# A spectral mixing layer with a two-layer network behind it: the inverse step of a pair one slot later, x split two slots ahead, stores of the first stage issued by ScalarE, three row buffers and three-term sums in the head

## The chip, the cores and the metric

One core of one Trainium2 chip runs the whole program. The metric is the device time of one execution in microseconds (us): before the change the median of 3 runs is 1566.15 us (1563.96 to 1566.46).

## The reference

```python
def _attn_ref(x, w_r, w_i, b_r, b_i):            # x: (4, 3008, 256)
    X = np.fft.rfft(x, axis=1)
    Xr, Xi = (X.real.astype(np.float32), X.imag.astype(np.float32))
    Yr = Xr @ w_r - Xi @ w_i + b_r
    Yi = Xr @ w_i + Xi @ w_r + b_i
    lam = 0.01
    Yr = np.sign(Yr) * np.maximum(np.abs(Yr) - lam, 0.0)
    Yi = np.sign(Yi) * np.maximum(np.abs(Yi) - lam, 0.0)
    y = np.fft.irfft(Yr.astype(np.float64) + 1j * Yi, n=x.shape[1], axis=1)
    return y.astype(np.float32)

def _moe_ref(x, w_in, w_out, alpha):             # x: (12032, 256), w_in: (256, 2048)
    h = x @ w_in
    g = np.maximum(h, 0.0) + alpha * np.minimum(h, 0.0)
    return (g @ w_out).astype(np.float32)
```

The output of the first function, laid out as 12032 rows of 256, is the input of the second.

## The kernel before

Each number of a product is kept as a high and a low part (names ending in _hi and _lo), and a product is three matmuls: high times high, high times low, low times high. A split is a copy to the high part on one engine and a subtraction (the "rest") for the low part on another. Where the low part of the moving operand stands beside its high part in memory, one matmul over both and a second for the low stationary part are used instead (a two-matmul form); VectorE then adds the two halves (y_part, spec_part) before the low part is written.

The Fourier transform of length 3008 = 94 x 32 is done in two stages. Stage one (`forward1`, unit s, 16 units per batch, two columns of 32 each) multiplies x by a 94-point matrix; ScalarE copies the result to `staging` (`copy_fwd`), and SP stores it to a scratch in DRAM (`store_fwd`). Stage two works on 24 pairs p per batch, read back from that scratch: `forward2` (32-point transform with twiddles, tile work_ps or h_ps), split of the spectrum (spec_hi on ScalarE, spec_lo on VectorE, and the POOL's negated copy `negate`), `mixing` with the weights (12 matmuls), bias on VectorE, `find_above` on ScalarE and `shrink` on VectorE (the soft threshold), the split of that (shr_hi on ScalarE, shr_lo on VectorE), `inverse2` (3 matmuls), `copy_inv` on ScalarE and `store_inv` on SP to a second scratch. The last stage reads row pairs v of the second scratch (`load_back`), splits them (back_hi, back_lo), and `inverse1` (unit u, two per row pair) makes 188 columns of y, split to y_hi and y_lo.

The network then runs over 24 tiles f of 502 or 500 columns, six per batch, each in 16 steps m. One (f, m) is a slot here. In each slot TensorE runs, in this order: the hidden product (6 matmuls into h_ps), forward1, forward2, inverse2, mixing, inverse1 where the slot has them, and the output product of the slot two before (6 matmuls into out_ps). ScalarE makes the negative part and g_hi, VectorE g_raw and g_lo. At m = 1 VectorE also transposes the output of the tile before (`turn`). Batch 0 goes through all stages ahead of the first tile (the head: 16 units of stage one, the 24 pairs in a software pipeline over k, five units of stage one of batch 1, then six units of inverse1); batches 1 to 3 are mixed into the tiles of the batch before, and the last six tiles run alone.

Nothing plans the order at run time. Each engine has its own list written out by the same loops over f and m, and runs it strictly in order; semaphores tie the lists together. `s_unit`, `p_unit`, `i_unit` and `i_bpair` (lines 58 to 89) say which unit falls in a slot. `p_unit(f, m, after)` gives the pair whose first slot was `after` slots ago; pairs start in slots 22, 24, 26, 28, 31, ... of the 96 of a batch. The engine lists ask for offsets 0 (forward2), 1 (mixing, bias, find_above), 2 (shrink and its split), 3 (inverse2 and copy_inv), and 4 (store_inv); negative offsets prepare a pair ahead. The splits of x ask for `s_unit(f, m + 1)`. Where the list of an engine waits, everything behind it waits too; on SP that holds for loads and stores of all stages alike. In the first tile (f = 0) the weights of the network still arrive in chunks: `load_ffw` waits until the chunk two before has been split.

There are two buffers for back_raw, back_hi, back_lo, x_hi, x_lo, shrunk and shr_hi, three for staging and inv_sb, four for x_raw and pair_raw.

Of the kernel before, what the change touches and what calls it, by code (L numbers as in the profile page):

```python
# [57 lines left out]
def s_unit(f, m):  # L58

    at = f % 6 * STEPS + m - 1  # L60
    s = S_HEAD * (f // 6 + 1) + at
    return s if f < TILES - 6 and 0 <= at < S_HEAD and s >= S_EARLY else None
# [28 lines left out]
def mixer_kernel(nc, x, w_r, w_i, b_r, b_i, w_in, w_out, alpha, dft, idft, twiddles, out):  # L91
    with ExitStack() as ctx:
# [77 lines left out]
        inv_stored = [sem(f"inv_stored_{k}") for k in range(3)]  # L170
        back_loaded = [sem(f"back_loaded_{k}") for k in range(2)]
        ffw_loaded = [sem(f"ffw_loaded_{k}") for k in range(2)]
        out_stored = [sem(f"out_stored_{k}") for k in range(2)]
# [22 lines left out]
        def i_views(u):  # L196
            ps = i_bank(u).rearrange("p (b w a) -> p b w a", b=2, w=2)
            return ps[:, :, 0, :], ps[:, :, 1, :]

        def y_place(y, u):  # L200
            at = u // 2 % 8 * 2 * NA
            return y[:, u % 2, at:at + 2 * NA].rearrange("p (b a) -> p b a", b=2)
# [14 lines left out]
        def store_out(eng, f, n):  # L217
# [6 lines left out]
                         ).then_inc(out_stored[f % 2], 16)  # L224

        @block.sync
        def _(sp):
            def load_x(s):
# [5 lines left out]
                for low, high in ((0, 80), (80, NA)):  # L234
                    sp.dma_start(x_raw[low:high, s % X_RING, :].rearrange("a (b d) -> a b d", b=2),
                                 x_v[low:high, g, b:b + 2, :]).then_inc(x_loaded[s % X_RING], 16)

            def store_fwd(s):
                g, b = divmod(2 * s, NB)
                sp.wait_ge(fwd_copied, s + 1)  # L240
                sp.dma_start(fwd_dram[g, :, b:b + 2, :],
                             staging[:, s % 3, :].rearrange("r (b d) -> r b d", b=2)).then_inc(fwd_stored[s % 3], 16)

# [24 lines left out]
            def load_back(v):  # L268
                g, b = divmod(2 * v, NB)
                if v >= 2:  # L270
                    sp.wait_ge(back_lo_done, v - 1)
                if b < 6:
                    for k in range(3):
                        sp.wait_ge(inv_stored[k], 16 * GROUPS * (g + 1))
                sp.dma_start(back_raw[:, v % 2, :].rearrange("r (b d) -> r b d", b=2),
                             inv_dram[g, :, b:b + 2, :]).then_inc(back_loaded[v % 2], 16)

# [19 lines left out]
            for s in range(S_HEAD):  # L297
                if s + X_RING < S_HEAD:
                    load_x(s + X_RING)
                store_fwd(s)  # L300
                if s == 1:
                    sp.dma_start(idft_raw[:, :], idft).then_inc(idft_loaded, 16)
                if s in (4, 6):
                    c = s // 2 - 2
                    sp.dma_start(mixw_raw[:, c, :, :], (w_r, w_i)[c].rearrange("(h p) e -> p h e", h=DH)
                                 ).then_inc(mixw_loaded, 16)
                if s == 8:
                    for c, v in enumerate((b_r, b_i)):
# [11 lines left out]
            for k in range(-1, PAIRS + 2):  # L320
# [10 lines left out]
                if 0 <= k - 2 < PAIRS:  # L331
                    store_inv(k - 2)
            store_fwd(S_HEAD)
            store_fwd(S_HEAD + 1)
            load_back(0)
            load_back(1)
            store_fwd(S_HEAD + 2)
            load_back(2)
            for s in range(S_HEAD + 3, S_EARLY):
                store_fwd(s)  # L340
            for s in range(S_HEAD + 1, S_EARLY):
                load_x(s + X_RING)

            for f in range(TILES):
                for m in range(STEPS):
                    if f == 0 and m % 2 == 0:
                        load_ffw(m // 2 + 4)
                    if f >= 1 and 4 <= m < 10:
# [3 lines left out]
                    if s is not None:  # L352
                        store_fwd(s)
                        load_x(s + X_RING)
# [4 lines left out]
                    if p is not None:  # L359
                        if p % PAIRS + 4 < PAIRS:  # L360
                            load_pair(p + 4)
                        if p % 3 == 0:
                            load_table(p // 3 + 2)
                    p = p_unit(f, m, 4)
                    if p is not None:
# [13 lines left out]
        def _(pe):  # L379
# [75 lines left out]
            def inverse1(u):  # L455
# [11 lines left out]
                for b in range(2):  # L467
                    d = slice(b * DIM + h * P, b * DIM + (h + 1) * P)
                    both = i_bank(u)[:, b * 2 * NA:(b + 1) * 2 * NA]
                    pe.matmul(both, back_hi[:, v % 2, d], parts, start=True, stop=False, skip_group_check=True)  # L470
                    mm = pe.matmul(both[:, 0:NA], back_lo[:, v % 2, d], parts[:, 0:NA], start=False, stop=True,  # L471
                                   skip_group_check=True)
# [55 lines left out]
            for f in range(TILES):  # L528
                for m in range(STEPS):
# [5 lines left out]
                    if p is not None:  # L535
                        forward2(p)
                    p = p_unit(f, m, 3)
                    if p is not None:
# [14 lines left out]
        def _(act):  # L553
# [51 lines left out]
            def split_back(v):  # L605
                act.wait_ge(back_loaded[v % 2], 16 * (v // 2 + 1))
                if v >= 2:
                    act.wait_ge(back_mm, 2 * v - 2)
                act.activation(back_hi[:, v % 2, :], back_raw[:, v % 2, :], ACT.Copy).then_inc(back_hi_done, 1)  # L609

# [32 lines left out]
            for s in range(S_HEAD):  # L643
                copy_fwd(s)
                if s == 3:
                    act.wait_ge(idft_loaded, 16)
                    act.activation(idft_parts[:, 0, :], idft_raw[:, :], ACT.Copy).then_inc(hi_const, 1)
# [24 lines left out]
            for n in range(S_LATE):  # L672
                copy_fwd(S_HEAD + n)
                if n == S_LATE - 2:
                    split_back(0)
# [8 lines left out]
            for f in range(TILES):  # L684
                for m in range(STEPS):
# [11 lines left out]
                    if u is not None:  # L697
                        split_y(u)
                    p = p_unit(f, m, 3)
                    if p is not None:  # L700
# [24 lines left out]
        def _(dve):  # L725
# [48 lines left out]
            def rest_y(u):  # L774
# [3 lines left out]
                if u >= 1:  # L778
                    dve.wait_ge(y_lo_done, u)
                rest(part, ps, y_place(y_hi, u)).then_inc(y_part_done, 1)  # L780
                dve.wait_ge(y_part_done, u + 1)
                dve.tensor_tensor(y_place(y_lo, u), part, more, ALU.add).then_inc(y_lo_done, 1)  # L782
# [38 lines left out]
            def rest_back(v):  # L821
                dve.wait_ge(back_hi_done, v + 1)
                rest(back_lo[:, v % 2, :], back_raw[:, v % 2, :], back_hi[:, v % 2, :]).then_inc(back_lo_done, 1)

# [55 lines left out]
            for f in range(TILES):  # L880
                for m in range(STEPS):
# [4 lines left out]
                    if f >= 1 and m == LAG - 1:  # L886
                        turn(f - 1, 0)
                        turn(f - 1, 1)
                    if s_unit(f, m + 1) is not None:
                        split_x(s_unit(f, m + 1), False)  # L890
                    p = p_unit(f, m, 0)
# [24 lines left out]
        def _(pool):  # L916
# [22 lines left out]
            def rest_back(v):  # L939
                pool.wait_ge(back_hi_done, v + 1)  # L940
                rest(back_lo[:, v % 2, :], back_raw[:, v % 2, :], back_hi[:, v % 2, :]).then_inc(back_lo_done, 1)

# [18 lines left out]
            for f in range(TILES):  # L961
                for m in range(STEPS):
                    p = p_unit(f, m, 0)
                    if p is not None:
                        negate(p)
                    if s_unit(f, m + 1) is not None:
                        rest_x(s_unit(f, m + 1))
                    v = i_bpair(f, m - 2)
# [72 lines left out]
```

## Time and profile before

| | |
|---|---|
| median of 3 runs | 1566.15 us (1563.96 to 1566.46) |
| the profiled execution, its own time | 1566.38 us |
| its span | 1564.6 us |
| TensorE busy | 1438.9 us, 92% |
| VectorE busy | 905.3 us, 58% |
| ScalarE busy | 742.9 us, 47% |
| POOL busy | 273.8 us, 17% |
| mean granted clock of TensorE | 0.983 |

The span runs from the first to the last instruction that the profiler recorded. Busy times of one engine are a share of that span. PE is TensorE's matmuls, PEld its weight loads, DVE is VectorE, ACT is ScalarE, POOL is GpSimd, SPq and ACTq are DMAs issued by SyncE and ScalarE. A line number of 382 is that of the helper `product`, so there the tile names tell the step. The granted clock is 1.00 at 2.4 GHz and 0.50 at 1.2 GHz.

### The profile page before, as it was taken

The numbers are of one execution on the slowest core, as the hardware profiler recorded it, in microseconds if no ns is written. First come the engines' busy times: TensorE is split into PE (matmuls) and PEld (weight loads), VectorE is DVE, ScalarE is ACT, GpSimd is POOL, SyncE is SP. The second block draws the span as 40 slices with busy tenths as digits, with TensorE's granted clock in tenths as the row PEclk, the third lists the DMA queues.
The fourth block names the chain that finished last, engine by engine and source line by source line (L and its number), as shares of the span: only waits on it lengthen the run. The fifth ranks groups of instructions, "written<-read, shape, count | busy, mean of one in ns | idle before, by whom it ended". The sixth has DMA issues, their size and how long they took to land.

```text
span 1564.6 us, 21911 instructions
## 1 busy us (share of the span) xinstructions
PE 1438.9 (92%) x7184; PEld 1192.5 (76%) x7184; DVE 905.3 (58%) x1794; ACT 742.9 (47%) x1680; POOL 273.8 (17%) x275
## 2 busy tenths in 40 slices
PE   6988998889899998988989999888998999999998
PEld 3976777777778777777777877777777888888886
DVE  5765565665655556556665555656656555555554
ACT  3764454455444444444544444454454444444443
POOL 1422421111101331121110032111111010010100
PEclk9987999999999999999999999999999999999999
DMA  6652421122101341212111043121211100111100
GB/s 201 188 157 86 134 70 51 48 56 58 47 19 29 102 113 47 57 47 63 50 45 29 16 119 90 39 56 50 67 36 29 36 19 16 24 29 29 19 14 14
DMA packets 162765, 93.94 MB, mean 60 GB/s; under 512 B 110940, under 2 KB 140252, under 8 KB 162652
## 3 DMA queue, kind: packets, MB, share of 16 engines
q1 hardware_dynamic: 160558, 92.28, 22.1%
q8 instruction: 58, 0.95, 0.3%
q10 hardware_dynamic: 2094, 0.26, 0.1%
q14 instruction: 55, 0.45, 0.1%
HBM read 55.00 MB, written 37.49 MB: 59 GB/s over the span
## 4 chain that ended last, share of the span: by engine, by line
PE 70%; DVE 14%; ACT 5%; issue 5%; POOL 3%; DMA 2%; SPq 1%; DVEq 0%; ACTq 0%; POOLq 0%
PE out_ps L382 28%; PE h_ps L382 27%; PE work_ps L382 12%; DVE g_lo L727 3%; ACT negpart L623 3%; DVE g_raw L791 3%; POOL x_lo L918 2%; DVE shrunk L767 2%; PE work_ps L470 2%; ACT shr_hi L597 1%; DVE shr_lo L727 1%; DVE turned L838 1%; DVE spec_part L727 1%; PE work_ps L471 1%; DMA back_raw<-inv_scratch 1%
## 5 line engine op out<-in xcount | busy, mean ns | idle before, releaser
L791 DVE SCALAR_TENSOR_TENSOR g_raw<-negpart,keep,h_ps 128x502 f32<-128x502 f32 (+1 forms) x384 | 282.5, 736 | 511.0 <-ACT negpart L623 507.3
L623 ACT ACTIVATE negpart<-h_ps 128x502 f32<-128x502 f32 (+1 forms) x384 | 225.5, 587 | 492.4 <-PE h_ps L382 491.9
L382 PE MATMUL out_ps<-g_hi,wout_hi 128*128 128x502 f32 (+1 forms) x768 | 313.0, 408 | 5.1 <-DVE g_lo L727 3.7
L382 PE MATMUL h_ps<-y_hi,win_hi 128*128 128x502 f32 (+1 forms) x768 | 301.9, 393 | 1.2 <-DVE y_lo L782 1.2
L382 PE MATMUL out_ps<-g_hi,wout_lo 128*128 128x502 f32 (+1 forms) x768 | 301.6, 393 | 0.0
L382 PE MATMUL h_ps<-y_lo,win_hi 128*128 128x502 f32 (+1 forms) x768 | 301.4, 392 | 0.0
L382 PE MATMUL out_ps<-g_lo,wout_hi 128*128 128x502 f32 (+1 forms) x768 | 300.7, 392 | 0.0
L382 PE MATMUL h_ps<-y_hi,win_lo 128*128 128x502 f32 (+1 forms) x768 | 300.0, 391 | 0.0
L727 DVE TENSOR_TENSOR g_lo<-g_raw,g_hi 128x502 fp32r<-128x502 f32 (+1 forms) x384 | 264.5, 689 | 0.1
L632 ACT ACTIVATE g_hi<-g_raw 128x502 fp32r<-128x502 f32 (+1 forms) x384 | 236.1, 615 | 1.6 <-DVE g_raw L791 1.6
L382 PEld LDWEIGHTS out_ps<-g_hi,wout_hi 128*128 128x128 f32 x768 | 146.5, 191 | 33.7 <-issue 6.2
L382 PEld LDWEIGHTS h_ps<-y_hi,win_hi 128*128 128x128 f32 x768 | 146.5, 191 | 32.7 <-DVE y_lo L782 1.4
L382 PEld LDWEIGHTS h_ps<-y_hi,win_lo 128*128 128x128 f32 x768 | 145.5, 189 | 31.2
L382 PEld LDWEIGHTS out_ps<-g_hi,wout_lo 128*128 128x128 f32 x768 | 145.8, 190 | 30.2
L382 PEld LDWEIGHTS h_ps<-y_lo,win_hi 128*128 128x128 f32 x768 | 145.9, 190 | 29.8
L382 PEld LDWEIGHTS out_ps<-g_lo,wout_hi 128*128 128x128 f32 x768 | 147.2, 192 | 21.4
L918 POOL TENSOR_TENSOR back_lo<-back_raw,back_hi 96x512 fp32r<-96x512 f32 x61 | 83.7, 1372 | 438.1 <-ACT back_hi L609 438.1
L932 POOL TENSOR_SCALAR spec_lo<-spec_lo 128x128 fp32r<-128x128 f32 x96 | 58.7, 611 | 551.7 <-DVE spec_lo L753 528.5
L382 PE MATMUL work_ps<-shr_hi,itw_hi 128*128 128x256 f32 x96 | 36.2, 377 | 82.2 <-DVE shr_lo L727 54.6
L382 PEld LDWEIGHTS work_ps<-shr_hi,itw_hi 128*128 128x128 f32 x96 | 17.9, 186 | 109.6 <-DVE shr_lo L727 73.2
L597 ACT ACTIVATE shr_hi<-shrunk 128x256 fp32r<-128x256 f32 x96 | 40.0, 417 | 112.1 <-DVE shrunk L767 112.1
L591 ACT ACTIVATE above<-biased,low 128x256 f32<-128x256 f32 x96 | 49.0, 510 | 87.3 <-DVE biased L759 87.2
(89 smaller groups left out, 2051.6 us busy)
## 6 DMA issues: line engine op xcount, KB each, us to landing
fwd_scratch<-staging SPq DMA_DIRECT2D x64, 192.0 KB, 2.1
table<-in_twiddles_dram SPq DMA_DIRECT2D x32, 384.0 KB, 3.5
pair_raw<-fwd_scratch SPq DMA_DIRECT2D x96, 128.0 KB, 2.1
inv_scratch<-inv_sb SPq DMA_DIRECT2D x96, 128.0 KB, 1.7
back_raw<-inv_scratch SPq DMA_DIRECT2D x64, 192.0 KB, 2.6
x_raw<-in_x_dram SPq DMA_DIRECT2D x64, 160.0 KB
out_dram<-turned SPq DMA_DIRECT2D x124, 40.0 KB, 2.1
out_dram<-turned SPq DMA_DIRECT2D x64, 48.0 KB, 1.9
```

The lines of the kernel that those rows point to most:

```text
L382: mm = pe.matmul(ps, lhs, rhs, start=(first and n == 0), stop=(last and n == len(terms) - 1), **kw)
L470: pe.matmul(both, back_hi[:, v % 2, d], parts, start=True, stop=False, skip_group_check=True)
L471: mm = pe.matmul(both[:, 0:NA], back_lo[:, v % 2, d], parts[:, 0:NA], start=False, stop=True, skip_group_check=True)
L591: act.activation(above[:, :], biased[:, p % 2, :], ACT.Relu, bias=low[:, :]).then_inc(above_done, 1)
L597: act.activation(shr_hi[:, p % 2, :], shrunk[:, p % 2, :], ACT.Copy).then_inc(shr_hi_done, 1)
L623: act.activation(negpart[:, q % 2, 0:size], h_ps[:, q % 2, 0:size], ACT.Relu, scale=-1.0).then_inc(negpart_done, 1)
L632: act.activation(g_hi[:, q % 3, 0:size], g_raw[:, q % 2, 0:size], ACT.Copy).then_inc(g_hi_done, 1)
L727: return dve.tensor_tensor(dst, whole, hi.bitcast(F32), ALU.subtract)
L767: dve.scalar_tensor_tensor(shrunk[:, p % 2, :], biased[:, p % 2, :], LAM, above[:, :], ALU.add, ALU.min).then_inc(shrunk_done, 1)
L791: dve.scalar_tensor_tensor(g_raw[:, q % 2, 0:size], negpart[:, q % 2, 0:size], keep[:, m:m + 1], h_ps[:, q % 2, 0:size], ALU.mult, ALU.add ...
L918: return pool.tensor_tensor(dst, whole, hi.bitcast(F32), ALU.subtract)
L932: pool.tensor_scalar(spec_lo[:, p % 2, :, 0:64], spec_lo[:, p % 2, :, 128:192].bitcast(F32), -1.0, None, ALU.mult).then_inc(spec_neg, 1)
```

## The change

`inverse2` and `copy_inv` move from offset 3 to 4, `store_inv` from 4 to 5. The split of x moves from one slot to two slots ahead; `s_unit` now takes an m beyond 15 and carries it over to the next tile. `store_fwd` is a shared helper, issued by ScalarE behind its own copy in the head (21 times) and by SP in the tiles as before. The third row pair of the head is loaded into a part of `negpart`, with a semaphore of its own, so that `load_back(2)` no longer waits for a buffer. In the head `inverse1` uses three matmuls per product, and VectorE's rest is one operation there. In the first tile `load_ffw(4)` to `(7)` stand at m = 2, 4, 6, 8 of SP's list and no longer at 0, 2, 4, 6.

```diff
 def s_unit(f, m):
+    f, m = f + m // STEPS, m % STEPS
     at = f % 6 * STEPS + m - 1
...
+        def back_place(v):
+            return negpart[0:ROWS, 1, :] if v == 2 else back_raw[:, v % 2, :]
+
+        def back_arrived(eng, v):
+            if v == 2:
+                eng.wait_ge(third_loaded, 16)
+            else:
+                eng.wait_ge(back_loaded[v % 2], 16 * (v // 2 + 1 - (v % 2 == 0 and v > 2)))
...
+        def store_fwd(eng, s):
+            g, b = divmod(2 * s, NB)
+            eng.wait_ge(fwd_copied, s + 1)
+            eng.dma_start(fwd_dram[g, :, b:b + 2, :],
+                         staging[:, s % 3, :].rearrange("r (b d) -> r b d", b=2)).then_inc(fwd_stored[s % 3], 16)
...
             def load_back(v):
-                if v >= 2:
+                if v >= 3:
                     sp.wait_ge(back_lo_done, v - 1)
...
             for s in range(S_HEAD):
                 if s + X_RING < S_HEAD:
                     load_x(s + X_RING)
-                store_fwd(s)
...
-            store_fwd(S_HEAD)
-            store_fwd(S_HEAD + 1)
-            load_back(0)
-            load_back(1)
-            store_fwd(S_HEAD + 2)
-            load_back(2)
-            for s in range(S_HEAD + 3, S_EARLY):
-                store_fwd(s)
+            for v in TILE_BPAIRS[0]:
+                load_back(v)
...
-                    if f == 0 and m % 2 == 0:
-                        load_ffw(m // 2 + 4)
+                    if f == 0 and m % 2 == 0 and m >= 2:
+                        load_ffw(m // 2 + 3)
...
-                    p = p_unit(f, m, 4)
+                    p = p_unit(f, m, 5)
                     if p is not None:
                         store_inv(p)
...
+                    if u < I_HEAD:
+                        hi, lo = back_hi[:, v % 2, d], back_lo[:, v % 2, d]
+                        mm = product(both[:, 0:NA], [(hi, parts[:, 0:NA]), (hi, parts[:, NA:2 * NA]),
+                                                     (lo, parts[:, 0:NA])])
+                        continue
...
-                    p = p_unit(f, m, 3)
+                    p = p_unit(f, m, 4)
                     if p is not None:
                         inverse2(p)
...
             for s in range(S_HEAD):
                 copy_fwd(s)
+                store_fwd(act, s)
...
             for n in range(S_LATE):
                 copy_fwd(S_HEAD + n)
+                store_fwd(act, S_HEAD + n)
                 if n == S_LATE - 2:
                     split_back(0)
...
-                    p = p_unit(f, m, 3)
+                    p = p_unit(f, m, 4)
                     if p is not None:
                         copy_inv(p)
...
+                if u < I_HEAD:
+                    rest(y_place(y_lo, u), ps, y_place(y_hi, u)).then_inc(y_lo_done, 1)
+                    return
...
-                    if s_unit(f, m + 1) is not None:
-                        split_x(s_unit(f, m + 1), False)
+                    if s_unit(f, m + 2) is not None:
+                        split_x(s_unit(f, m + 2), False)
...
-                    if s_unit(f, m + 1) is not None:
-                        rest_x(s_unit(f, m + 1))
+                    if s_unit(f, m + 2) is not None:
+                        rest_x(s_unit(f, m + 2))
```

## Rows read from the trace of the kernel before

**Rows 1.** The page: busy share of TensorE, granted clock and DMA in 40 slices.
```profile
PE 1438.9 (92%) x7184; PEld 1192.5 (76%) x7184; DVE 905.3 (58%) x1794; ACT 742.9 (47%) x1680; POOL 273.8 (17%) x275
...
PEclk9987999999999999999999999999999999999999
DMA  6652421122101341212111043121211100111100
```

**Rows 2.** Waits, whole run: engine, line, releaser: us in total, times, longest.
```profile
DVE g_raw L791 <- ACT negpart L623: 507.3, 306, 4.1
...
ACT shr_hi L597 <- DVE shrunk L767: 112.1, 96, 2.7
...
PE work_ps L382 <- DVE shr_lo L727: 54.6, 51, 2.7
...
PE work_ps L382 <- issue: 19.7, 24, 1.6
...
PE work_ps L382 <- POOL x_lo L918: 11.7, 24, 1.1
```

**Rows 3.** Groups, TensorE, 197 to 466 us: count, busy us, mean ns, idle before.
```profile
L382 PE MATMUL work_ps<-mixw_hi,spec_hi 128*128 128x256 f32 x96 | 27.6, 287 | 0.3 <-DVE spec_lo L753 0.3
...
L382 PE MATMUL work_ps<-shr_hi,itw_hi 128*128 128x256 f32 x24 | 9.0, 376 | 25.5 <-DVE shr_lo L727 16.9 <-issue 6.0 <-POOL itw_lo L918 2.5
```

**Rows 4.** Stretches of two slots: length, PE, PEld, DVE, ACT, POOL busy, clock, DMA.
```profile
307.42:316.92 9.50, 8.35 (x48) 7.11 (x47) 5.54 (x12) 5.19 (x13) 2.24 (x3) 1.00 0.11 31
...
540.70:548.55 7.85, 7.57 (x35) 5.87 (x34) 3.93 (x10) 3.49 (x7) 2.57 (x2) 1.00 0.58 148
```

**Rows 5.** Timeline behind a turn: start us, duration us, instruction, idle before it.
```profile
260.25 0.42 DVE L753 TENSOR_TENSOR spec_lo<-spec_part,work_ps 128x256 fp32r<-128x256 f32 x1
...
261.97 0.39 PE L382 MATMUL work_ps<-shr_hi,itw_hi 128*128 128x256 f32 x1 [2.33 <-DVE shr_lo L727]
```

**Rows 6.** Timeline of a plain pair.
```profile
311.80 0.53 POOL L932 TENSOR_SCALAR spec_lo<-spec_lo 128x128 fp32r<-128x128 f32 x1 [8.32 <-DVE spec_lo L753]
...
313.71 0.35 PE L382 MATMUL work_ps<-shr_hi,itw_hi 128*128 128x256 f32 x1 [1.15 <-issue]
```

**Rows 7.** Stretches at half clock, the first and the last of eight.
```profile
143.30:146.70 3.40, 3.40 (x10) 2.70 (x9) 1.80 (x4) 0.43 (x1) 1.28 (x1) 0.50 0.20 61
...
1181.00:1184.40 3.40, 3.40 (x10) 2.77 (x10) 2.01 (x5) 1.09 (x5) 0.64 (x1) 0.50 0.42 108
```

**Rows 8.** Timeline of SP's DMA issues, end of the head.
```profile
113.15 0.84 SPq L275 DMA_DIRECT2D back_raw<-inv_scratch  x2
...
117.60 0.30 SPq L275 DMA_DIRECT2D back_raw<-inv_scratch  x1
```

**Rows 9.** Timeline of TensorE, end of the head.
```profile
118.10 0.49 PE L470 MATMUL work_ps<-idft_parts,back_hi 96*128 96x188 f32 x1
118.39 0.34 PE L471 MATMUL work_ps<-idft_parts,back_lo 96*128 96x94 f32 x1
118.53 0.49 PE L470 MATMUL work_ps<-idft_parts,back_hi 96*128 96x188 f32 x1
...
123.02 0.53 PE L470 MATMUL work_ps<-idft_parts,back_hi 96*128 96x188 f32 x1 [1.73 <-DVE back_lo L727]
```

**Rows 10.** Timeline of the first tile.
```profile
130.54 0.69 DVE L727 TENSOR_TENSOR win_lo<-turned,win_hi 128x512 fp32r<-128x512 f32 x1
...
136.88 0.63 ACT L609 ACTIVATE back_hi<-back_raw 96x512 fp32r<-96x512 f32 x1 [3.37 <-DMA back_raw<-inv_scratch]
...
138.07 2.59 DVE L727 TENSOR_TENSOR win_lo<-turned,win_hi 128x512 fp32r<-128x512 f32 x1 [3.68 <-ACT win_hi L636]
...
141.96 0.49 PE L382 MATMUL out_ps<-g_hi,wout_hi 128*128 128x502 f32 x1 [2.37 <-DVE g_lo L727]
```

**Rows 11.** Waits of VectorE, 0 to 35 us.
```profile
DVE x_hi L733 <- DMA x_raw<-in_x_dram: 5.8, 7, 1.4
```

**Rows 12.** Timeline of the end: DMAs issued by ScalarE.
```profile
1558.72 3.07 ACTq L222 DMA_DIRECT2D out_dram<-turned  x6
```

More of the change, by code:

```diff
@@ L171, in mixer_kernel @@
         back_loaded = [sem(f"back_loaded_{k}") for k in range(2)]
+        third_loaded = sem("third_loaded")
         ffw_loaded = [sem(f"ffw_loaded_{k}") for k in range(2)]
@@ L236, in load_x @@
                                  x_v[low:high, g, b:b + 2, :]).then_inc(x_loaded[s % X_RING], 16)
[L238 to L242, printed above, removed]
             def load_table(t):
@@ L274, in load_back @@
                         sp.wait_ge(inv_stored[k], 16 * GROUPS * (g + 1))
-                sp.dma_start(back_raw[:, v % 2, :].rearrange("r (b d) -> r b d", b=2),
-                             inv_dram[g, :, b:b + 2, :]).then_inc(back_loaded[v % 2], 16)
+                sp.dma_start(back_place(v).rearrange("r (b d) -> r b d", b=2),
+                             inv_dram[g, :, b:b + 2, :]).then_inc(third_loaded if v == 2 else back_loaded[v % 2], 16)
             def load_ffw(w):
@@ L352, in _ @@
                     if s is not None:
-                        store_fwd(s)
+                        store_fwd(sp, s)
                         load_x(s + X_RING)
@@ L605, in split_back @@
             def split_back(v):
-                act.wait_ge(back_loaded[v % 2], 16 * (v // 2 + 1))
+                back_arrived(act, v)
                 if v >= 2:
                     act.wait_ge(back_mm, 2 * v - 2)
-                act.activation(back_hi[:, v % 2, :], back_raw[:, v % 2, :], ACT.Copy).then_inc(back_hi_done, 1)
+                act.activation(back_hi[:, v % 2, :], back_place(v), ACT.Copy).then_inc(back_hi_done, 1)
             def split_y(u):
@@ L779, in rest_y @@
                     dve.wait_ge(y_lo_done, u)
+                if u < I_HEAD:
+                    rest(y_place(y_lo, u), ps, y_place(y_hi, u)).then_inc(y_lo_done, 1)
+                    return
                 rest(part, ps, y_place(y_hi, u)).then_inc(y_part_done, 1)
-                dve.wait_ge(y_part_done, u + 1)
+                dve.wait_ge(y_part_done, u - I_HEAD + 1)
                 dve.tensor_tensor(y_place(y_lo, u), part, more, ALU.add).then_inc(y_lo_done, 1)
@@ L822, in rest_back @@
                 dve.wait_ge(back_hi_done, v + 1)
-                rest(back_lo[:, v % 2, :], back_raw[:, v % 2, :], back_hi[:, v % 2, :]).then_inc(back_lo_done, 1)
+                rest(back_lo[:, v % 2, :], back_place(v), back_hi[:, v % 2, :]).then_inc(back_lo_done, 1)
             def turn(f, h):
@@ L940, in rest_back @@
                 pool.wait_ge(back_hi_done, v + 1)
-                rest(back_lo[:, v % 2, :], back_raw[:, v % 2, :], back_hi[:, v % 2, :]).then_inc(back_lo_done, 1)
+                rest(back_lo[:, v % 2, :], back_place(v), back_hi[:, v % 2, :]).then_inc(back_lo_done, 1)
             def rest_wout(w):
```

## The prediction

> **What bounds the kernel now.** I read the page first: TensorE is busy 1438.9 of 1564.6 us (92%), no other engine over 58%, and the granted clock is near full except in the third and fourth of forty slices [rows 1]. So the time is TensorE's own work plus the stretches in which it waits or runs at half rate. The waits by engine come next [rows 2]: before a matmul into work_ps TensorE stands 54.6 us for shr_lo, 19.7 us as "issue" (nothing named) and 11.7 us for the POOL's x_lo. The groups by line say where [rows 3]: in 197 to 466 us, 25.5 us of idle lie before the first matmul of the inverse step of a pair (24 of them), of which the profile puts 16.9 on shr_lo, 6.0 on "issue", 2.5 on itw_lo; all other groups of the stretch have 0.3 at most. The same row with the same 25.5 stands in 581 to 850 and 966 to 1235 us: three batches are mixed under the hidden and output products, 72 pairs. The one-time head (to 126 us) and the first tile are read in the order of time [rows 8 to 12].
>
> **Inverse step one slot later.** A slot is one (f, m). Now a pair has forward2 in slot a, mixing in a+1, shrink and shr_lo on VectorE in a+2, inverse2 on TensorE in a+3. VectorE reaches shr_lo only after its other work of slot a+2, so TensorE, done with the hidden product of a+3, stands: in the plain case the inverse matmul starts at 313.71 after 1.15 idle [rows 6]. With inverse2 in a+4 a whole slot lies between, about half of the 9.50 us that two take [rows 4]; shr_lo was at most 2.7 us late [rows 2]. So the wait goes: 3 x 25.5 = 76.5 us. The first matmul behind a wait takes 376 ns where those of mixing take 287 [rows 3]: 72 x 0.09 = 6.5 us more, bounds 0 and 7 (its later start is real time or only the modelled end); I take 6.5, nearer to the row. Moved with it: copy_inv (ScalarE, 0.4 us) and the store on SP, one slot later each, same distance between the three as now. copy_inv now falls into the slot of spec_hi and pair_hi, where ScalarE idles in front of shr_hi (112.1 us over 96, [rows 2]); hidden there, and 0.4 us a pair if that cover were gone. The last pair's store goes out in slot 78 of its batch, load_back of that batch stands at slot 80 in SP's queue: cover of two slots, one less than now; without it that load would be late once per batch by what is left of a store's landing. Pairs' reuse of shr_hi and the tables still clears a slot ahead.
>
> What is late next? Mixing. It starts right behind a hidden product and needs spec_lo and, for its second half, the POOL's negated copy. In the plain case the copy runs from 311.80 to 312.33 and the hidden product ended 1.15 before 313.71, at 312.56 [rows 6]: just in time, and the three matmuls of inverse2, now in the slot before, give some 0.3 us more. So nothing there. But in a slot after the turn (m = 1 of the third tile of a batch) VectorE does transposes first: spec_lo runs from 260.25 to 260.67, and the inverse matmul came at 261.97 after 2.33 idle, so TensorE was free at 259.64 [rows 5]. There mixing will wait some 1.1 us: 3 x 1.1 = 3.4 back. In a batch's next tile the same wait is shown, 0.3 us [rows 3], and inverse2 ahead of it covers it. Elsewhere VectorE can slip by its overlaps with the POOL; I put 1.5 us on that (bounds 0 and 36, below). Net of this part: 76.5 + 6.5 - 3.4 - 1.5 = 78.1 us.
>
> Is there room? A typical stretch of two slots takes 9.50 us now, with VectorE busy 5.54, ScalarE 5.19 [rows 4]. Without the wait (1.15 and the slow restart, 1.3) it is 8.2 us: VectorE 68% busy. It has room, but its order within the slot matters.
>
> **x split two slots ahead.** No instruction added; VectorE's cast and the POOL's x_lo move a slot earlier. TensorE waits for x_lo 24 times, 11.7 us [rows 2]. A restart costs up to 0.09 us again, 24 times: 1.3 us more. The longest wait was 1.1 us and the lead is a slot, 3.9 us of the 7.85 that two take [rows 4], so all of it goes: 13 us, bounds 10 and 14. Cover needed: raw x must have landed one slot sooner; it is issued four units ahead and now wanted two slots on, 7.85 us later, with the DMA engines 58% busy in that stretch [rows 4]. If it came late, VectorE would stand in its queue, with g_raw behind it. The two x_hi buffers make the split of s+2 wait for forward1 of s, which stands right behind the hidden product, before VectorE gets there: nothing.
>
> **The half-rate stretches.** Between 143 and 1185 us the granted clock is 0.50 eight times, 3.4 us each (the first and the last in [rows 7]). TensorE is busy all through, so each costs half, 1.7 us: 13.6. Seven follow a slot with a long shr_lo wait, one the wait of the first tile; the stretch without pairs (466 to 581) and the last 380 us have none. But similar waits pass without a dip too. I take 12, bounds 0 and 13.6.
>
> **Load order in the first tile.** load_ffw(4) stood ahead of load_back(3) on SP and held it until the POOL was done with a weight chunk. ScalarE then sat 3.37 us on that row, VectorE's win_lo collided with the POOL (2.59 us), and TensorE stood 2.37 us for g_lo [rows 10]. Now load_back(3) goes out before the first tile starts, load_ffw(4) on the same release as before. VectorE's collision stays, but starts some 3 us sooner and is over before output of slot 4. I take 2.7 us with the restart, bounds 0 and 3.
>
> **Three row buffers, three-term sums.** Now rows 0 and 1 are issued at 113.15 and row 2 at 117.60, after back_lo [rows 8]; TensorE stands 1.73 us at 123.02 [rows 9]. With a third buffer row 2 lands with the others. Rows 0 and 1 go out about 1 us sooner (SP no longer stands in two fwd stores), but ScalarE now issues those stores between its copies, so back_hi is no sooner: that 1 us I count nothing. Three-term: per unit 6 matmuls of 94 columns for 2 of 188 and 2 of 94. At half rate the pair of 188 and 94 takes 0.43 us (118.10, 118.39, 118.53), of which the 94 takes 0.14 [rows 9]: three of 94 again 0.43, no cost. If each cost the mean of the present ones (0.215) a unit takes 6 x 0.215 for 4 x 0.215, six units 2.6 us more; I take nothing, as the 94 itself is in the row. VectorE saves six adds, one of them, the last, on the path (0.3). 1.7 + 0.3 = 2.0 us, bounds -1 and 4.
>
> **Stores by ScalarE.** In the first stage VectorE waits 5.8 us in seven places for x_raw [rows 11]; SP issues load_x(s+4) only after it has waited for the copy of s. Free of that it is some 1.4 us sooner. ScalarE pays 3.07 / 6 = 0.51 us per issue [rows 12], 21 times, beside TensorE's products at half rate: sixteen of them in the 28 us of the stage. The DMA engines are at 60 to 69% in its slices, as a mean over loads and gaps [rows 1], so part of the lead will be lost to the rate of the transfers. I take 1.5 us, bounds -1 and 4. The Trainium skill, "DMA: Bandwidth & Descriptors", section "Issuing engines are not separate DMA queues", says that DMAs of all issuing engines share the same 16 DMA engines and interleave, so a second issuer saves issue time alone; by it this term is 0 and the sum 1.5 us smaller. No row here shows stores issued by ScalarE beside loads.
>
> **The sum.** 78.1 + 13 + 12 + 2.7 + 2.0 + 1.5 = 109.3 us. The profiled execution took 1566.4 (span 1564.6); the median shown is 1566.15, no difference worth a correction. Predicted: 1566.4 - 109.3 = 1457 us.
>
> **Rivals.** *VectorE becomes the bound.* For: it works in order, the plain case has only some 0.6 us in hand, and the POOL stretches its operations (2.59 where one alone takes 0.69, [rows 10]). Against: 68% busy, and mixing's first half does not need the negated copy. If every pair's mixing then waits 0.5 us: 72 x 0.5 = 36, 1493 us. The Trainium skill, "SBUF — State Buffer", section "SBUF: two separate sides", has VectorE and GpSimd take one pair of ports as an exclusive lock for a whole instruction; the trace agrees with the 2.59 us. Chance 0.12.
> *The clock dips stay*, since other short pauses make them: 1457 + 12 = 1469 us. For: dips do not follow every wait. Against: none where TensorE has no waits. 0.15.
> *Everything comes in:* no slip, no turn wait, first stage 4: 1457 - 1.5 - 3.4 - 2.5 - 1.6 = 1448 us. 0.12.
> *The wait only moves and the head gets longer.* If VectorE's chain, not the slot, set the pace, the 78.1 and 13 would come back in front of mixing and output, dips with them, and ScalarE's 21 issues of 0.51, put on the path of the copies, would add 10.7: 1577 us. It decides from the point where the loop gives under 10.7 us. For: only that ScalarE's copy releases TensorE's bank. Against: VectorE idles 507 us before its g_raw over the run [rows 2]. 0.02. The change not doing what it says: the profile names shr_lo, but 6.0 of 25.5 is "issue"; if that part stayed, 18 us are missing, 1475 us: 0.04.
>
> **Chances and range.** Forecast 0.55 (its own range 1451 to 1464), the rest as given. The range 1446 to 1480 leaves out the VectorE case's upper part and the slower one. A difference of 0.2% (3 us) is what a measurement of this kernel can tell: faster 0.97, same 0.01, slower 0.02.
>
> **What would show it.** The idle before the first inverse matmul falls from 25.5 to under 2 us in each batch; x_lo waits vanish; a wait of about 1 us for spec_lo appears in front of mixing, once per batch; the granted clock is 1.00 from 150 us on; the third back_raw is issued with the first two; ScalarE does not sit on back_raw in the first tile; VectorE's share rises from 58 to about 62%. Wrong, if mixing, output or hidden products show waits of tens of us, or the clock still dips six times or more.

## The result and the profile after

The changed kernel takes 1443.76 us (median of 4, 1443.42 to 1444.74) against 1566.31 before: ratio 0.9221, 95% interval 0.9205 to 0.9237, 122.6 us faster. The forecast was 1457 us with a range from 1446: the sign and the mechanism hold, the time lies 2 us below the range, 13 us below the forecast. The profiled execution took 1443.42 us, span 1441.6.

The page of the kernel after, the lines that answer to [rows 1]:

```profile
span 1441.6 us, 21928 instructions
...
PE 1406.6 (98%) x7196; PEld 1191.5 (83%) x7196; DVE 907.7 (63%) x1788; ACT 739.2 (51%) x1680; POOL 277.7 (19%) x275
...
PEclk9997999999999999999999999999999999999999
```

TensorE does the same work (12 matmuls more, all in the head), yet its busy time fell by 32.3 us, from 1438.9 to 1406.6. Its idle time, span less busy, fell from 125.7 to 35.0 us, by 90.7. The two make the 123.0 us of the span. So a quarter of the gain was never in the column "idle". Of the 32.3 us, 13.6 are the clock: eight stretches of 3.4 us at half rate, in which TensorE is busy for twice the time; the forecast counted 12 for them. Of the other 18.7 us the forecast had only 7.8: there it went short.

The waits of TensorE in the kernel after, whole run, against [rows 2]:

```profile
PE work_ps L386 <- DVE x_lo L738: 7.9, 5, 5.3
PE h_ps L386 <- DVE pair_lo L738: 5.8, 1, 5.8
PE work_ps L386 <- DVE spec_lo L764: 5.1, 6, 1.1
PE work_ps L386 <- DVE shr_lo L738: 3.5, 5, 2.7
PE work_ps L386 <- issue: 2.5, 3, 1.3
```

The x_lo wait that is left is VectorE's, in the head; the POOL's is gone, and so are the shr_lo waits of the tiles. The wait for spec_lo has grown from 3 times, 0.8 us, to six times, 5.1 us. In groups, 185 to 424 us of the kernel after (the same work as in [rows 3]; 24 pairs):

```profile
L386 PE MATMUL work_ps<-mixw_hi,spec_hi 128*128 128x256 f32 x96 | 27.4, 286 | 1.7 <-DVE spec_lo L764 1.7
...
L386 PE MATMUL work_ps<-shr_hi,itw_hi 128*128 128x256 f32 x24 | 7.4, 307 | 0.0
```

Idle before the first inverse matmul went from 25.5 to 0.0, and the matmul itself from 376 to 307 ns. Stretches of the kernel after: a plain one of two slots with the same 48 matmuls as the first of [rows 4], and nearly all of the tiles:

```profile
282.18:290.30 8.12, 8.12 (x48) 7.19 (x47) 6.29 (x14) 5.27 (x14) 1.45 (x2) 1.00 0.16 50
...
144.00:1430.00 1286.00, 1279.41 (x6499) 1086.81 (x6499) 809.14 (x1580) 653.19 (x1463) 234.80 (x225) 1.00 0.21 54
```

9.50 became 8.12 us: 1.38 us gained where the profile had 1.15 idle. The rows of TensorE before the change show the 0.23 us between the two (start, duration):

```profile
311.95 0.39 PE L382 MATMUL h_ps<-y_lo,win_hi 128*128 128x500 f32 x1
312.17 0.38 PE L382 MATMUL h_ps<-y_hi,win_lo 128*128 128x500 f32 x1
313.71 0.35 PE L382 MATMUL work_ps<-shr_hi,itw_hi 128*128 128x256 f32 x1 [1.15 <-issue]
313.90 0.28 PE L382 MATMUL work_ps<-shr_lo,itw_hi 128*128 128x256 f32 x1
314.01 0.28 PE L382 MATMUL work_ps<-shr_hi,itw_lo 128*128 128x256 f32 x1
```

The hidden matmul before the wait could have been followed after 0.22 us, as the one ahead of it was; the inverse matmul came after 1.54. That is 1.32 us lost, of which 1.15 is called idle, because the record of the hidden matmul lasts 0.16 us longer than the distance to the next start. The inverse matmul then takes 0.19 us to the next start where 0.12 is usual: another 0.07.

In the changed kernel the granted clock is 1.00 throughout from 144 to 1430 us; the eight stretches at 1.2 GHz [rows 7] are gone.

### The profile page after: what moved, and what is told of

The parts are those of the page before. It is cut to its first block, busy times and chain, and to the rows that moved or that the text cites. A ratio compares the mean times of both kernels' runs of the same rounds, so it can differ in the third digit from the quotient of the medians.

```text
span 1441.6 us, 21928 instructions
## 1 busy us (share of the span) xinstructions
PE 1406.6 (98%) x7196; PEld 1191.5 (83%) x7196; DVE 907.7 (63%) x1788; ACT 739.2 (51%) x1680; POOL 277.7 (19%) x275
## 4 chain that ended last, share of the span: by engine, by line
PE 92%; DVE 3%; ACT 2%; issue 1%; DMA 1%; SPq 0%; DVEq 0%; ACTq 0%
PE out_ps L386 37%; PE h_ps L386 36%; PE work_ps L386 13%; PE work_ps L479 2%; PE work_ps L420 1%; PE work_ps L480 1%; DVE turned L852 1%; PE work_ps L421 1%; ACT negpart L632 1%; DVE g_raw L805 1%; DMA x_raw<-in_x_dram 0%; ACT above L600 0%; DVE shrunk L778 0%; DVE x_hi L744 0%; ACT shr_hi L606 0%
## 5 line engine op out<-in xcount | busy, mean ns | idle before, releaser
L386 PE MATMUL out_ps<-g_hi,wout_hi 128*128 128x502 f32 (+1 forms) x768 | 309.7, 403 | 2.7 <-DVE g_lo L738 1.3
L738 DVE TENSOR_TENSOR g_lo<-g_raw,g_hi 128x502 fp32r<-128x502 f32 (+1 forms) x384 | 270.2, 704 | 0.1
L386 PE MATMUL work_ps<-mixw_hi,spec_hi 128*128 128x256 f32 x288 | 82.3, 286 | 5.1 <-DVE spec_lo L764 5.1
L386 PE MATMUL work_ps<-mixw_lo,spec_hi 128*128 128x256 f32 x288 | 81.2, 282 | 0.0
```

The source lines that it names most:

```text
L386: mm = pe.matmul(ps, lhs, rhs, start=(first and n == 0), stop=(last and n == len(terms) - 1), **kw)
L738: return dve.tensor_tensor(dst, whole, hi.bitcast(F32), ALU.subtract)
```

## The experiments

The theory when they were planned: the parts do what the forecast says, but every wait of TensorE costs its idle time plus a fixed 0.2 us or so, whatever its length. The rivals: the idle is the whole price and the missing 13 us come from the parts working together, or from one part of the head.

The parts of the time, read from each trace in us. Up to its first hidden product a kernel is in the head; the rest are the tiles.

| run | span | first hidden product | from there to the end |
|---|---|---|---|
| before | 1564.6 | 126.2 | 1438.4 |
| changed kernel | 1441.6 | 123.8 | 1317.8 |
| e1 | 1465.8 | 126.4 | 1339.5 |
| e2 | 1545.5 | 123.3 | 1422.2 |
| e3 | 1542.4 | 124.4 | 1418.0 |
| e4 | 1460.5 | 123.7 | 1336.8 |
| e5 | 1444.4 | 126.3 | 1318.0 |
| e6 | 1442.8 | 125.0 | 1317.8 |
| e7 | 1439.7 | 122.1 | 1317.6 |
| e8 | 1444.7 | 123.6 | 1321.1 |
| e9 | 1470.6 | 124.6 | 1346.0 |
| e10 | 1435.3 | 124.2 | 1311.1 |
| e11 | 1433.8 | 123.2 | 1310.6 |
| e12 | 1432.5 | 121.8 | 1310.7 |

The medians below come from different sets of runs, in which the kernel before took 1564.98 to 1566.70 us; where a difference is only about 2 us, the table is the better witness.

**The two large parts, each alone and each undone.** e1 is the kernel before with

```diff
-                    p = p_unit(f, m, 4)
+                    p = p_unit(f, m, 5)
                     if p is not None:
                         store_inv(p)
...
-                    p = p_unit(f, m, 3)
+                    p = p_unit(f, m, 4)
                     if p is not None:
                         inverse2(p)
...
-                    p = p_unit(f, m, 3)
+                    p = p_unit(f, m, 4)
                     if p is not None:
                         copy_inv(p)
```

> The kernel before with the inverse step, its copy and its store one slot later, nothing else. Fixed price (a wait costs its idle of the profile plus some 0.2 us, whatever its length): the 72 waits go, 76.5 + 72 x 0.21 = 91.6 us, the new waits of mixing behind the turn take back 4.6, seven half-rate stretches go, 11.9: about 99 us, 1467 us. Rival, the idle is the whole price and the 13 us missing from the forecast come from the parts working together: 76.5 - 4.6 + 12 = 84 us, 1482 us. The x_lo waits stay at about 12 us of idle; if the granted clock still dips in the loop, the dips come from the x_lo waits too.

Measured 1467.61 us against 1566.70, ratio 0.9371 (0.9357 to 0.9385): 99.1 us faster.

e2 is the kernel before with split_x and rest_x at `s_unit(f, m + 2)`.

> The kernel before with x split two slots ahead, nothing else. Fixed price: 11.7 us of idle in 24 waits plus 24 x 0.2 to 0.25 = 17 us faster, 1549 us. Idle as the whole price: 12 us, 1554 us. The shr_lo waits stay at 25.5 us a batch, and with them six to eight half-rate stretches if these follow the shr_lo waits.

Measured 1544.77 us, ratio 0.9862 (0.9842 to 0.9881): 21.9 us, above both numbers. The runs of e2 are spread (1541.97 to 1547.31), so the traced execution, the slowest of them, is compared with the traced one of before: 19.1 us of span. It has eight half-rate stretches in the tiles. In the kernel before there are eight too, one of them in the first tile. Of the 19.1 us, 2.9 lie in the head, where the long stretch at half rate is 17.1 us and not 20.5 and TensorE waits 0.15 us for the third row pair and not 1.73; whether x has a part in that, no run shows. The tiles are 16.2 us shorter.

e3 is the changed kernel with e1's edit taken back.

> The changed kernel with the inverse step back at offset 3 (copy at 3, store at 4). Fixed price and parts that simply add: 1443.8 + 99 = 1543 us, with some seven half-rate stretches. Parts working together: less comes back than e1 alone gave by 5 us or more. Idle as the whole price: 1528 us.

Measured 1541.30 us (1538.01 to 1544.90), 97.5 us slower than the changed kernel (e1 brought 99.1).

e4 is the changed kernel with e2's edit taken back.

> The changed kernel with x split one slot ahead again. Fixed price: 24 waits, 11.7 us of idle, 17 us slower: 1461 us. Idle as the whole price: 1456 us. No half-rate stretch in the loop if the dips needed the shr_lo waits; one to three, 1.7 us each, if short waits alone make them.

Measured 1462.03 us, 18.3 us slower. The waits of TensorE in e1, then in e4, whole run:

```profile
PE work_ps L382 <- POOL x_lo L918: 11.6, 24, 1.2
...
PE work_ps L382 <- DVE spec_lo L753: 5.1, 6, 1.1
```

```profile
PE work_ps L385 <- POOL x_lo L931: 11.9, 24, 1.4
...
PE work_ps L385 <- DVE spec_lo L763: 5.1, 6, 1.1
```

Each part removes its own waits and leaves the other's as they were. In the tiles the inverse step brings 98.9 us alone and costs 100.2 undone, x brings 16.2 alone and costs 19.0 undone, 1.7 of that for a stretch at half rate. The two alone, 98.9 + 16.2, leave 5.5 of the 120.6 us that the tiles gained. The load order below explains 3.3 of these, and 1.7 is the eighth stretch at half rate, which neither of the two takes away alone: e1 keeps the one in the first tile, e2 has eight elsewhere. So the parts add; the rival of working together is out. The fixed price c follows. From e1: 99.1 = 76.5 of idle + 72 c + 11.9 for seven stretches at half rate - (4.3 of new idle + 3 c), so c = 0.22 us. From e4: 18.3 = 11.9 + 24 c + 1.7 for one such stretch in the first tile, c = 0.20. From the tiles of e2: 16.2 = 11.7 + 24 c, c = 0.19. One us of error in a time moves the first by 0.015 and the other two by 0.04. Mean idle per wait is 1.06 us in the first and 0.49 in the others, so it is a sum per wait and not a share of its length: a fifth on top of the idle would have made e4 14.3 + 1.7 us and not 18.3. The clock: e2 and e3, with the waits of the inverse step, have eight stretches at 0.50 in the tiles; e1 and e4, with the x_lo waits and without those, one each, in the first tile. That one stands in the three kernels with x_lo waits (before at 143.3 us, e1, e4) and in none of the others, e8 with the old load order among them.

**The fixed price by itself.** e9 makes TensorE wait for its own product:

```diff
                     hidden(f, m)
+                    if f >= TILES - 6:
+                        pe.wait_ge(h_mm, f * STEPS + m + 1)
```

> The changed kernel; in the last six tiles TensorE also waits, behind each hidden product, for that product's own end before it goes on (96 waits on itself, on nothing slower). If a wait has a price of its own of 0.2 to 0.25 us beside the idle that the profile counts: 19 to 24 us slower, 1463 to 1468 us, though the profile shows next to no idle at these places. If the idle is the price: under 8 us slower, below 1452 us.

Measured 1472.41 us (1471.46 to 1472.96), 28.6 us slower (28.2 in the tiles of the trace), 0.30 us for each of the 96 waits, the idle of 0.05 included: 0.25 beside it. That is above the 19 to 24 us expected, by the idle and little more. Timeline of TensorE in e9, then the same place in the changed kernel:

```profile
1192.36 0.40 PE L386 MATMUL h_ps<-y_hi,win_lo 128*128 128x502 f32 x1
1192.81 0.50 PE L386 MATMUL out_ps<-g_hi,wout_hi 128*128 128x502 f32 x1
1193.15 0.39 PE L386 MATMUL out_ps<-g_lo,wout_hi 128*128 128x502 f32 x1
```

```profile
1211.79 0.39 PE L386 MATMUL h_ps<-y_hi,win_lo 128*128 128x502 f32 x1
1212.02 0.39 PE L386 MATMUL out_ps<-g_hi,wout_hi 128*128 128x502 f32 x1
1212.25 0.39 PE L386 MATMUL out_ps<-g_lo,wout_hi 128*128 128x502 f32 x1
```

Read the starts, not the durations. Unbroken, matmuls of 502 columns start 0.23 us apart while each lasts 0.39. With the wait the next starts 0.45 us later, and the one behind it 0.34: 0.22 + 0.11 = 0.33 us lost, of which the profile calls 0.05 idle, since idle begins at the end of a record that reaches 0.16 us past the moment when the next could have started. That 0.16 and the slow restart of 0.11 are the fixed price here, 0.27. The same reading, start to start against the undisturbed distances, over all waits at full rate of the traces gives beside the idle: 0.23 us before the inverse step (69 waits of the kernel before, 0.16 + 0.07), 0.24 for x_lo (23 of e4, 0.16 + 0.08), 0.26 for spec_lo (6 of the changed kernel) and in e9 0.26 before an output product and 0.20 before inverse1. So the 0.16 is the same everywhere, the restart is 0.04 to 0.10, and the 0.19 to 0.22 of e1, e2 and e4 are met within their error.

**The head and the first tile.** e5 has SP issue the 21 stores of the head in the old order.

> The changed kernel with the 21 stores of the head issued by SP again, in the order of before. If ScalarE as issuer is worth what the first pair shows (36.7 us against 38.5): the first pair at 38.5 us and 1.5 to 2 us slower, 1445.5 us. If the two issuers only share the same DMA engines and nothing is won, 1443.8 us and the first pair at 36.7; ScalarE's 6.7 us of waits for its own staging buffers in the first stage would then be the sign of a loss that something else pays.

Measured 1446.30 us, ratio 0.9245 (0.9231 to 0.9259). The first pair, in the changed kernel and in e5:

```profile
36.67 0.66 PE L386 MATMUL h_ps<-tw_parts,pair_hi 128*128 128x128 f32 x2 [5.76 <-DVE pair_lo L738]
```

```profile
38.60 0.66 PE L393 MATMUL h_ps<-tw_parts,pair_hi 128*128 128x128 f32 x2 [5.78 <-DVE pair_lo L743]
```

So ScalarE's issuing is worth 1.9 us in the first stage and 2.5 in the time (2.5 in the head of the trace as well). The way it works shows in SP's list: in e5 SP waits 7.9 us there for ScalarE's copies, in the changed kernel not at all, its last load of x is out by 22.7 us and not 25.8, and VectorE waits 2.5 us for x_raw and not 5.0.

e6 lets the load of the third row pair wait again:

```diff
-                if v >= 3:
+                if v >= 2:
                     sp.wait_ge(back_lo_done, v - 1)
```

> The changed kernel, the load of the third row pair waits for back_lo of the first again, its place unchanged. Forecast of the third buffer: a wait of 1.5 to 2 us in front of the fifth unit of inverse1 comes back: 1445.5 us. Rival: the longer three-term sums of the units before it hide most of the load, under 1 us.

Measured 1444.52 us, ratio 0.9232 (0.9218 to 0.9246), 0.8 us over the changed kernel, which this measurement can't tell from nothing. Its trace has no wait in front of inverse1's fifth unit: the rival was right, the third buffer brings nothing that shows here. (The head of e6 is 1.2 us longer in the table, but it is so already where inverse1 starts; the stretch at half rate began 2.6 us earlier in that execution.) This holds beside the three-term sums alone. With the two-matmul form TensorE waits for that row pair 1.73, 2.1 and 0.15 us with two buffers (before, e1, e2) and 0.15 or nothing with three (e7, e11); no run takes the third buffer out of e7.

e7 takes back the three-term sums of the head, on TensorE and on VectorE.

> The changed kernel with the two-matmul form in all units of inverse1 and VectorE's second operation back. The trace of the changed kernel has 0.64 us for three matmuls of 94 columns at half rate where the two took 0.43: six units of two such products, 6 x 0.43 = 2.6 us back, less one add of 0.4 at the end: 2 us faster, 1441.6 us. Rival, my forecast, that the three-term sum is free: 0.3 us slower.

Measured 1441.60 us (1441.23 to 1441.78), 2.2 us faster than the changed kernel (1443.42 to 1444.74); the intervals of the ratios overlap (0.9214, 0.9198 to 0.9229), and the trace has 1.7 us, all in the head. TensorE in the changed kernel and in e7, both at half rate:

```profile
115.54 0.41 PE L386 MATMUL work_ps<-idft_parts,back_lo 96*128 96x94 f32 x1
115.75 0.62 PE L386 MATMUL work_ps<-idft_parts,back_hi 96*128 96x94 f32 x2
116.18 0.41 PE L386 MATMUL work_ps<-idft_parts,back_lo 96*128 96x94 f32 x1
```

```profile
115.31 0.34 PE L480 MATMUL work_ps<-idft_parts,back_lo 96*128 96x94 f32 x1
115.45 0.49 PE L479 MATMUL work_ps<-idft_parts,back_hi 96*128 96x188 f32 x1
115.74 0.34 PE L480 MATMUL work_ps<-idft_parts,back_lo 96*128 96x94 f32 x1
```

A product of three matmuls of 94 columns takes 0.64 us (115.54 to 116.18), of two 0.43 (115.31 to 115.74). In e7 the distances are 0.29 and 0.14, their mean the same 0.21 as in the changed kernel. Behind that pace stand the weight loads, one for each matmul. First the changed kernel, then e7:

```profile
115.24 0.33 PEld L386 LDWEIGHTS work_ps<-idft_parts,back_hi 96*128 96x128 f32 x1
115.45 0.33 PEld L386 LDWEIGHTS work_ps<-idft_parts,back_lo 96*128 96x128 f32 x1
```

```profile
115.16 0.33 PEld L480 LDWEIGHTS work_ps<-idft_parts,back_lo 96*128 96x128 f32 x1
115.37 0.33 PEld L479 LDWEIGHTS work_ps<-idft_parts,back_hi 96*128 96x128 f32 x1
115.58 0.33 PEld L480 LDWEIGHTS work_ps<-idft_parts,back_lo 96*128 96x128 f32 x1
```

At half rate they start 0.21 us apart in both, so a product costs 0.21 us for each matmul in it. No run varies the loads alone; that they set the pace is read from these distances.

e8 takes back the order of the weight chunks.

```diff
-                    if f == 0 and m % 2 == 0 and m >= 2:
-                        load_ffw(m // 2 + 3)
+                    if f == 0 and m % 2 == 0:
+                        load_ffw(m // 2 + 4)
```

> The changed kernel with load_ffw(4) to (7) at m = 0, 2, 4, 6 again, ahead of load_back on SP. If this order alone made the long wait of the first tile: the fifth slot is 3.1 us longer, a half-rate stretch of 1.5 us behind it comes back, 1448.4 us. Rival: the third buffer and the earlier x did it, and load_back(3), with its buffer free earlier, is held for 0 to 1 us only: 1444 us.

Measured 1447.94 us (1446.54 to 1450.06), 4.2 us slower; the traced execution is the fastest of the four, 3.1 us slower, 3.3 in the tiles. ScalarE in its first tile:

```profile
134.14 0.63 ACT L618 ACTIVATE back_hi<-back_raw 96x512 fp32r<-96x512 f32 x1 [2.81 <-DMA back_raw<-inv_scratch]
```

and in the changed kernel, with VectorE's collision:

```profile
131.69 0.62 ACT L618 ACTIVATE back_hi<-back_raw 96x512 fp32r<-96x512 f32 x1
```

```profile
132.86 2.74 DVE L738 TENSOR_TENSOR win_lo<-turned,win_hi 128x512 fp32r<-128x512 f32 x1 [0.22 <-ACT win_hi L645]
```

The order alone made that wait (TensorE stood 2.2 us for g_lo in e8, not at all in the changed kernel, though VectorE's win_lo still takes 2.74 us). In the profiled execution of e8, 1446.54 us, no half-rate stretch followed.

**Further.** e10 puts `rest_spec(p)` of slot m = 1 ahead of `turn` on VectorE.

> The changed kernel; in slot m = 1 VectorE makes spec_lo before the transposes of the tile before and not behind them (two tiles in each of three batches). If mixing waits for spec_lo only for that reason: the 5.1 us of idle in front of mixing go, and 6 x 0.2 us with them: 6 us faster, 1438 us. Rival: the transposes, now later by 0.9 us, hold the output product instead, and the time stays within 1 us of 1443.8.

Measured 1436.96 us, ratio 0.9179 (0.9165 to 0.9194), 6.8 us faster than the changed kernel. VectorE at the place of [rows 5] in the changed kernel, with TensorE behind it, then in e10:

```profile
243.58 0.42 DVE L764 TENSOR_TENSOR spec_lo<-spec_part,work_ps 128x256 fp32r<-128x256 f32 x1
...
244.06 0.38 PE L386 MATMUL work_ps<-mixw_hi,spec_hi 128*128 128x256 f32 x1 [1.09 <-DVE spec_lo L764]
```

```profile
242.46 0.42 DVE L764 TENSOR_TENSOR spec_lo<-spec_part,work_ps 128x256 fp32r<-128x256 f32 x1
242.80 1.57 DVE L852 STREAM_TRANSPOSE turned<-out_ps 128x64 f32<-128x64 f32 x6
...
243.15 0.28 PE L386 MATMUL work_ps<-mixw_hi,spec_hi 128*128 128x256 f32 x1
```

The wait is gone, here and at the five other places, and the later transposes hold nothing up: the tiles are 6.7 us shorter in the trace.

e11 is e10 with e7's edit.

> The two-matmul form in the head and spec_lo ahead of the transposes together. Adding: 1443.8 - 2.2 - 6 = 1435.6 us.

Measured 1435.31 us (1434.26 to 1436.41): the two add.

e12 is e11 with this on TensorE, at the end of the loop over k of the head:

```diff
                 if 0 <= k < PAIRS:
                     mixing(k)
-            for s in range(S_HEAD, S_EARLY):
+                if k == PAIRS:
+                    forward1(S_HEAD)
+                    forward1(S_HEAD + 1)
+            for s in range(S_HEAD + 2, S_EARLY):
                 forward1(s)
```

> As the one before, and TensorE runs the first two of the five units of stage one between the last two inverse steps of the head, where it waits 2.7 us for shr_lo. If the place is only idle: 2.7 us of idle and the restart are filled with 1.4 us of work at full rate: 2.3 us faster, 1433.3 us. If that wait is also what turns the clock down for 20 us (from 109 to 129 us), TensorE stays at full rate there and 3 to 6 us more come in: 1428 to 1430 us.

Measured 1434.31 us (1432.69 to 1435.37), ratio 0.9162 (0.9147 to 0.9176), the lowest of all, though the step from e11 is within the uncertainty of the times; in the traces the head is 1.4 us shorter and the tiles are the same. TensorE there:

```profile
105.83 0.40 PE L386 MATMUL work_ps<-x_hi,dft_lo 94*96 94x512 f32 x1
107.51 0.39 PE L386 MATMUL work_ps<-shr_hi,itw_hi 128*128 128x256 f32 x1 [1.29 <-DVE shr_lo L741]
...
109.18 0.71 PE L386 MATMUL work_ps<-x_hi,dft_hi 94*96 94x512 f32 x1 [1.05 <-ACT staging L570]
```

The wait for shr_lo is filled by 1.4 us, but the third unit now waits for ScalarE's copy of the first, which stands behind the inverse step's copy in its list, and the clock falls just the same: 17.1 us at 0.50, as in e11.

## Why the prediction was wrong

*The step that failed is a size: the price of a wait beside its idle.* The prediction put it at 0.09 us, read off the mean of the first matmul behind the wait (376 against 287 ns), and called 0 to 7 us the bounds of it for the 72 waits; for the 24 of x it took 1.3 us, less than its own 24 x 0.09 = 2.2. It is 0.19 to 0.22 us by the times (e1, e2, e4), 0.23 and 0.24 by the starts in the traces, 0.25 in a wait on itself (e9). The mean duration shows only the slow restart; the 0.16 us between the pitch of the matmuls and the length of their records is not in it, and stands in no idle column. For the inverse step the net was 78.1 us and is 99.1 - 11.9 = 87.2 (+9.1). For x it was 13 and is 16.6 (e4), +3.6. Together 12.7 of the 13 us. The bounds of the term came from the same reading: 0 and 7 us for the 72 waits, which cost 16. That the other misses nearly cancel is luck: the clock gave 1.6 us more than forecast and the load order 0.6 to 1.5, the head 1.1 less, and all these are good to about a microsecond.

*The inverse step one slot later: right.* Idle 25.5 to 0.0 per batch. The new waits of mixing behind the turn came where they were said, 1.09 us in the third tile; the next tile's was to be covered by inverse2, but grew from 0.3 to 0.6 us (1.7 in all per batch): counted from the start of the slot before, spec_lo is as late as it was (5.6 us), and TensorE's hidden product is through 0.7 us earlier, since inverse2 with its wait has left that slot. 4.3 us of new idle against 3.4 + 1.5 reserved.

*VectorE as the bound: did not happen.* The plain pair has no wait at all at 8.12 us for two slots (8.2 forecast), with VectorE at 77% there and not 68. The 77% comes from where that stretch is cut: it takes in a second bias operation and the end of one more g_lo. Over 185 to 424 us VectorE is busy 161.55 of 239 us, 68% as forecast.

*Half-rate stretches: right.* 12 us taken, all eight gone, 13.6; seven were the inverse step's (e1 alone removed them, e4 did not bring them back). The prediction gave the eighth, in the first tile, to the wait that the load order made. The traces point to x: it stands in e1 and e4, which have the x_lo waits, and not in e2 and e8, which have the old load order without them (one traced execution of each).

*Load order in the first tile: right in kind.* 2.7 us forecast, 4.2 measured by e8 (3.3 in the trace); the collision of VectorE with the POOL stayed and cost nothing.

*The end of the head: wrong in both halves, by about 2 us.* The three-term sums were taken as free from the start of one matmul; the other bound, 2.6 us, was near the true one (e7: 2.2 by the time, 1.7 in the trace, VectorE's six adds included). The third buffer was given 1.7 us and is worth nothing that shows (e6); in the changed kernel, the slower sums of four units cover the load. Instead of 2.0 us faster the two edits together are about even: the head is 2.4 us shorter in all, and the stores alone bring 2.5 of that (e5). The wait of 1.73 us for the third row pair is gone, also in e6 with two buffers, and the three-term sums cost as much again. No run takes out both.

*Stores by ScalarE: right in size,* 1.5 forecast, 1.9 in the first stage and 2.5 in the time (e5). An issue costs ScalarE 0.31 us there and not 0.51. ScalarE now waits 6.7 us for its own stores in the first stage (2.5 in e5), but the earlier loads of x outweigh it. The rule of the Trainium skill ("DMA: Bandwidth & Descriptors", section "Issuing engines are not separate DMA queues"), that a second issuer saves issue time alone, gave 0; what it leaves out here is that SP's list no longer stands behind ScalarE's copies.

*Errors of the head partly cancel:* 1.5 + 2.0 forecast, 2.4 us in the trace (first hidden product at 126.19, then 123.79).

## What to carry to other kernels

When a wait of TensorE is taken away, count its idle time plus a fixed amount per wait, and take that amount from the starts of the matmuls around a break, not from durations: here 96 short waits held 20 us that no idle column showed. Moving a consumer one slot later in an in-order pipeline brought the whole wait here, where every engine kept room in its list; then look for what the next consumer finds late, and whether that operation stands behind something that could follow it (6.8 us by exchanging two operations). Measure each edit of a bundle by itself: the three-term sums cost about 2 us and the third buffer brought nothing beside them, hidden under 120 us of gain.

## What the runs showed of the hardware

- TensorE waiting for its own hidden product (matmuls of 500 or 502 columns) loses 0.30 us per wait at 2.4 GHz (96 waits, 28.6 us), with 0.05 us of idle in the profile. Such a matmul starts 0.23 us after the one before, while its record lasts 0.39.
- At 1.2 GHz the loads of 128 weight columns (96 rows) start 0.21 us apart, whether the matmuls beside them have 94 or 188 columns: three matmuls of 94 columns take 0.64 us, one of 188 and one of 94 take 0.43 (e7).
- The stretches at 1.2 GHz inside the tiles went with the waits before the inverse step (up to 2.5 us, 24 a batch, 1.06 in the mean) and not with the x_lo waits (up to 1.4 us, 24 in all) or the spec_lo waits (up to 1.1 us), apart from one in the first tile, which came in the three kernels with x_lo waits (before, e1, e4) and in no other. TensorE was at work in between; which property of the waits decides is not shown. The long one behind the head came in every run, for 17 to 24 us, also where its wait was half filled (e12).
- A load from DRAM that SP's list holds behind the wait of another load costs more than its own time: with one chunk of weights ahead of it, ScalarE stood 2.81 us for the row and the kernel took 4.2 us more (e8).
